# Second MLP: the seven products of a pair in one run, accumulated in two PSUM banks

**Trace summary.** How to read it: one execution, slowest core, us unless ns; L and a number is a source line. 1 busy time by engine, 2 the same in 40 slices (tenths; PEclk the granted TensorE clock), 3 DMA queues, 4 the chain that set the end, 5 groups by cost and what they waited for, 6 DMA issues and landing times.

```text
span 814.9 us, 12604 instructions
## 1 busy us (share of the span) xinstructions
PE 806.9 (99%) x4994; PEld 714.9 (88%) x4994; DVE 535.8 (66%) x790; ACT 357.0 (44%) x539; POOL 151.1 (19%) x215
## 2 busy tenths in 40 slices
PE   8999999999999999999999999999999999999998
PEld 7999999888888888888889888888998999899996
DVE  6766655554545545445647788878777777877775
ACT  4544433434334333334344455456445445535534
POOL 4432244403340431304420111120000000000000
PEclk9999999999999999999999999999999999999999
DMA  7653365434342443327763274398324366522402
GB/s 259 216 165 109 117 211 181 144 104 158 127 165 81 140 133 115 118 90 262 264 217 136 91 252 162 129 369 312 144 91 157 116 254 234 222 91 98 174 0 78
DMA packets 41593, 132.16 MB, mean 162 GB/s; under 512 B 7104, under 2 KB 10944, under 8 KB 41536
## 3 DMA queue, kind: packets, MB, share of 16 engines
q1 hardware_dynamic: 29088, 83.38, 28.4%
q0 software_dynamic: 12448, 47.98, 17.2%
HBM read 91.49 MB, written 35.91 MB: 156 GB/s over the span
## 4 chain that ended last, share of the span: by engine, by line
PE 96%; DMA 1%; DVE 1%; SPq 1%; ACT 1%; issue 0%; ACTq 0%
PE psum L1297 8%; PE psum L1298 8%; PE psum L1296 8%; PE psum L1159 8%; PE psum L1160 8%; PE psum L1161 8%; PE psum L1146 8%; PE psum L1274 7%; PE psum L1272 7%; PE psum L1273 7%; PE psum L1147 7%; PE psum L1148 7%; PE psum L1103 1%; PE psum L1069 1%; SPq L438 1%; DMA pool_words<-kT 1%
## 5 line engine op out<-in xcount | busy, mean ns | idle before, releaser
L821 DVE TENSOR_TENSOR pool_words<-psum,pool_words 128x512 f32<-128x512 f32 (+1 forms) x80 | 51.0, 637 | 128.7 <-ACT pool_words L560 128.7
L1159 PE MATMUL psum<-g_hi,w_hi 128*128 128x512 f32 (+1 forms) x320 | 117.8, 368 | 1.1 <-DMA pool_words<-pool_words 1.1
L1161 PE MATMUL psum<-g_hi,w_lo 128*128 128x512 f32 (+1 forms) x320 | 117.6, 367 | 0.0
L1160 PE MATMUL psum<-g_lo,w_hi 128*128 128x512 f32 (+1 forms) x320 | 117.5, 367 | 0.0
L1146 PE MATMUL psum<-x_hi,w_hi 128*128 128x512 f32 (+1 forms) x300 | 111.9, 373 | 0.0
L1148 PE MATMUL psum<-x_hi,w_lo 128*128 128x512 f32 (+1 forms) x300 | 110.3, 368 | 0.0
L1147 PE MATMUL psum<-x_lo,w_hi 128*128 128x512 f32 (+1 forms) x300 | 110.2, 367 | 0.0
L560 ACT ACTIVATE pool_words<-psum 128x512 f32<-128x512 f32 (+1 forms) x80 | 44.3, 553 | 148.5 <-PE psum L1148 140.2
L1273 PE MATMUL psum<-w_lo,w_hi 128*128 128x384 f32 x288 | 97.0, 337 | 0.0
L1274 PE MATMUL psum<-w_hi,w_lo 128*128 128x384 f32 x288 | 97.0, 337 | 0.0
L1272 PE MATMUL psum<-w_hi 128*128 128x384 f32 x288 | 96.6, 335 | 0.0
(11 more groups left out here) (123 smaller groups left out, 1514.5 us busy)
## 6 DMA issues: line engine op xcount, KB each, us to landing
w_hi<-s_hi SPq DMA_DIRECT2D x24, 896.0 KB, 4.6
w_lo<-s_lo SPq DMA_DIRECT2D x24, 896.0 KB, 6.7
pool_words<-w_out POOLq DMA_DIRECT2D x28, 256.0 KB, 4.3
w_hi<-t_hi SPq DMA_DIRECT2D x18, 384.0 KB, 5.6
w_lo<-t_lo SPq DMA_DIRECT2D x18, 384.0 KB, 6.2
pool_words<-w POOLq DMA_DIRECT2D x20, 256.0 KB, 4.0
pool_words<-qT SPq DMA_DIRECT2D x18, 256.0 KB, 4.1
pool_words<-kT SPq DMA_DIRECT2D x18, 256.0 KB, 5.0
```

Of the source, the lines that this page charges most:

```text
L1159: pe.matmul(ps, w_hi[:, 1, cols], g_hi[:, s, here], start=f == 0, stop=False)
L1160: pe.matmul(ps, w_hi[:, 1, cols], g_lo[:, s, here], start=False, stop=False)
L1161: mm = pe.matmul(ps, w_lo[:, 1, cols], g_hi[:, s, here], start=False, stop=f == FT - 1)
```

**Old kernel.**

| | before |
| --- | --- |
| time, median of 3 (lowest to highest) | 816.29 us (816.22 to 816.89) |
| span of the profiled execution | 814.9 us |
| PE busy | 806.9 us (99%) |
| PEld (weight load) busy | 714.9 us (88%) |
| DVE busy | 535.8 us (66%) |
| ACT busy | 357.0 us (44%) |
| share of PE in the chain that ended last | 96% |

**Reference program.**

```python
def _attn_ref(q, k, v):                      # q, k, v: (4, 8, 576, 64)
    ...
    scores = scale * np.matmul(q_c, k_c.transpose(0, 1, 2, 4, 3))   # chunks of 64
    ...
    out = np.matmul(attn, v_c)
    return out.reshape(B, H, S, D).astype(np.float32)
...
def _moe_ref(x, w_in, w_out):                # x 2304x512, w_in 512x2048, w_out 2048x512
    h = x @ w_in
    g = h - np.tanh(h)
    return (g @ w_out).astype(np.float32)
...
def _moe2_ref(x, w_in, w_out):               # same shapes
    h = x @ w_in
    sp = np.where(h > 20.0, h, np.log1p(np.exp(np.minimum(h, 20.0))))
    g = h * np.tanh(sp)
    return (g @ w_out).astype(np.float32)
...
def reference(**kwargs):
    ...
    attn_out = _attn_ref(**attn_kwargs)
    ...
    x = np.ascontiguousarray(attn_out.transpose(0, 2, 1, 3)).reshape(B * S, H * D)
    x = _moe_ref(x=x, **moe_kwargs)
    return _moe2_ref(x=x, **moe2_kwargs)
```

**Change tried.** From pair 2 on TensorE does the seven products of a pair without a break, in the order M1, M2, M6, M5, M7, M3, M4, and then the 12 triples. M1, M6, M7 and M4 add up in bank 6 (one accumulation, read in between), M5 and M3 in bank 7 behind M2. ScalarE copies the partial sums after M1, M6, M5 and M4; VectorE does three additions a pair (after M2, M7, M3) where it did six. The activations of the two units of a pair run side by side behind M4, and their end reaches into the next pair. The special handling of the last two units in halves is gone.

```diff
@@ constants
-TRIPLES_AFTER = (2, 2, 1, 1, 1, 3, 2)
-TRIPLES_IN_RUNS = (0, 4, 0, 4, 0, 4, 0)
-RUN_PAIRS = range(10, ALL_PAIRS - 1)
-LAST_UNITS = 2 * ALL_PAIRS - 2
+FIRST_RUN = 2
+RUN_ORDER = (M1, M2, M6, M5, M7, M3, M4)
+IN_FIRST_BANK = (M1, M6, M7, M4)
+RUN_STARTS, RUN_STOPS = (M1, M2, M5), (M4, M2, M3)
@@ product_ps
-            at = {0: (6, 7, 4, 5, 6, 7, 7), 1: (4, 5, 6, 7, 6, 7, 7)}.get(pair, (6, 7, 6, 7, 6, 7, 7))
+            if pair >= FIRST_RUN:
+                return bank[6 if i in IN_FIRST_BANK else 7][:, 0:HALF_TOKENS]
+            at = ((6, 7, 4, 5, 6, 7, 7), (4, 5, 6, 7, 6, 7, 7))[pair]
@@ GpSimd, add_tokens (M4)
-                    pool.tensor_tensor(b21, b22, b21, ALU.subtract).then_inc(token_sums, 1)
+                    pool.tensor_tensor(b21, b21, b22, ALU.subtract).then_inc(token_sums, 1)
@@ ScalarE
+            def keep_part(pair, i):
+                act.wait_ge(product_ready, 7 * pair + RUN_ORDER.index(i) + 1)
+                if i == M4:
+                    to = c_words[:, 0, 0, :]
+                else:
+                    to = u_words[:, (M1, M6, M5).index(i), :]
+                act.activation(to, product_ps(pair, i), ACT.Copy).then_inc(part_kept, 1)
...
+            for pair in range(FIRST_RUN, ALL_PAIRS):
+                seam = pair // PAIRS - 1 if pair % PAIRS == 1 and pair > PAIRS else None
...
+                keep_part(pair, M1)
+                unit_hi(2 * pair - 1)
+                keep_part(pair, M6)
+                keep_part(pair, M5)
...
+                keep_part(pair, M4)
+                if seam is not None:
+                    keep_out(seam, 0)
+                u_exp(2 * pair)
...
+                u_exp(2 * pair + 1)
...
+                inverse(2 * pair)
+                inverse(2 * pair + 1)
+                unit_hi(2 * pair)
+            unit_hi(2 * ALL_PAIRS - 1)
@@ VectorE
+            def take_sum(pair, i):
+                to, part, kept = {M2: (c_words[:, 1, 0, :], 0, 1), M7: (c_words[:, 0, 1, :], 2, 3), M3: (c_words[:, 1, 1, :], 1, 2)}[i]
+                dve.wait_ge(product_ready, 7 * pair + RUN_ORDER.index(i) + 1)
+                dve.wait_ge(part_kept, parts_before(pair) + kept)
+                if i == M2:
+                    dve.wait_ge(gate_done, 2 * pair)
+                dve.tensor_tensor(to, u_words[:, part, :], product_ps(pair, i), ALU.add).then_inc(sums_taken, 1)
...
+            for pair in range(FIRST_RUN, ALL_PAIRS):
...
+                gate_product(2 * pair - 1)
+                if pair > FIRST_RUN:
+                    unit_lo(2 * pair - 2)
+                take_sum(pair, M2)
+                unit_lo(2 * pair - 1)
+                take_sum(pair, M7)
+                take_sum(pair, M3)
...
+                clamp(2 * pair)
...
+                clamp(2 * pair + 1)
+                square_term(2 * pair)
...
+                square_term(2 * pair + 1)
...
+                gate(2 * pair)
+                gate_ratio(2 * pair + 1)
@@ TensorE, product
                     if i == M1:
-                        pe.wait_ge(sums_taken, 6 * (pair - 1) + 4)
+                        if pair == FIRST_RUN:
+                            pe.wait_ge(sums_taken, sums_before(pair) - 2)
+                        else:
+                            pe.wait_ge(part_kept, parts_before(pair))
+                    if i == M2:
+                        pe.wait_ge(sums_taken, sums_before(pair))
                     if i == M6:
-                        pe.wait_ge(sums_taken, 6 * pair)
+                        pe.wait_ge(part_kept, parts_before(pair) + 1)
+                    if i == M5:
+                        pe.wait_ge(sums_taken, sums_before(pair) + 1)
                     if i == M7:
-                        pe.wait_ge(m1_kept, pair + 1)
+                        pe.wait_ge(part_kept, parts_before(pair) + 2)
+                    if i == M3:
+                        pe.wait_ge(part_kept, parts_before(pair) + 3)
                     if i == M4:
-                        pe.wait_ge(sums_taken, 6 * pair + 1)
...
+                        pe.wait_ge(sums_taken, sums_before(pair) + 2)
@@ TensorE, order
-            for pair in range(2, ALL_PAIRS):
-                triple = 0
-                for i in range(7):
+            for pair in range(FIRST_RUN, ALL_PAIRS):
+                if pair == FIRST_RUN:
+                    for j in range(OUT_TILES):
+                        y2(2 * pair - 3, j)
+                for i in RUN_ORDER:
                     product(pair, i)
-                    for _ in range((TRIPLES_IN_RUNS if pair in RUN_PAIRS else TRIPLES_AFTER)[i]):
-                        y2(2 * pair - 3 + triple // OUT_TILES, triple % OUT_TILES)
-                        triple += 1
+                for u in range(2 * pair - (2 if pair == FIRST_RUN else 3), 2 * pair - 1):
+                    for j in range(OUT_TILES):
+                        y2(u, j)
```

More of the change, by code:

```diff
@@ L249, in product_ps, with parts_before, sums_before @@
         def product_ps(pair, i):
-            at = {0: (6, 7, 4, 5, 6, 7, 7), 1: (4, 5, 6, 7, 6, 7, 7)}.get(pair, (6, 7, 6, 7, 6, 7, 7))
+            if pair >= FIRST_RUN:
+                return bank[6 if i in IN_FIRST_BANK else 7][:, 0:HALF_TOKENS]
+            at = ((6, 7, 4, 5, 6, 7, 7), (4, 5, 6, 7, 6, 7, 7))[pair]
             return bank[at[i]][:, 0:HALF_TOKENS]
+        def parts_before(pair):
+            return 4 * (pair - FIRST_RUN)
+        def sums_before(pair):
+            return 6 * FIRST_RUN + 3 * (pair - FIRST_RUN) if pair >= FIRST_RUN else 6 * pair
         def attention_banks(t):
@@ L493, in _ @@
                 if pair % PAIRS == PAIRS - 1 and pair + 1 < ALL_PAIRS:
-                    for i in range(7):
-                        sp.wait_ge(product_ready, 7 * pair + i + 1)
+                    for at, i in enumerate(RUN_ORDER):
+                        sp.wait_ge(product_ready, 7 * pair + at + 1)
                         load_tokens(pair // PAIRS + 1, i)
@@ L661, in unit_hi @@
                 act.activation(unit_words(g_hi, x_hi, u), work_b[u % 2], ACT.Copy).then_inc(unit_hi_done, 1)
[L663 to L670, removed]
             def keep_m1(pair):
@@ L682, in keep_out @@
                 act.activation(out_sb[:, j, :], y2_ps[j], ACT.Copy).then_inc(out_kept_act, 1)
-            act.preload_act_table_set("natural_log_exp_and_others")
[L685 to L708, removed]
+            def keep_part(pair, i):
[5 more added lines that the diff above has]
+                act.activation(to, product_ps(pair, i), ACT.Copy).then_inc(part_kept, 1)
+            act.preload_act_table_set("natural_log_exp_and_others")
+            for pair in range(FIRST_RUN):
                 if pair > 0:
                     u_exp(2 * pair - 1)
-                if 1 < pair < ALL_PAIRS or pair == 0:
+                if pair == 0:
                     keep_m1(pair)
[L713 to L719, removed]
                 if pair > 0:
@@ L722, in _ @@
                     inverse(2 * pair - 1)
-                if pair == 1:
                     keep_y(GROUPS - 1)
                     keep_m1(pair)
[L726 to L729, removed]
                     unit_hi(2 * pair - 1)
+                u_exp(2 * pair)
[3 more added lines that the diff above has]
+                if pair == FIRST_RUN:
+                    u_exp(2 * pair - 1)
+                    unit_hi(2 * pair - 2)
+                    inverse(2 * pair - 1)
+                keep_part(pair, M1)
+                unit_hi(2 * pair - 1)
+                keep_part(pair, M6)
+                keep_part(pair, M5)
                 if pair in LATE_STEP_AT:
@@ L734, in _ @@
                     split_w2_out_hi(LATE_SPLIT_AT[pair])
-                if pair < ALL_PAIRS:
-                    u_exp(2 * pair)
-                    inverse(2 * pair)
+                keep_part(pair, M4)
+                if seam is not None:
+                    keep_out(seam, 0)
+                u_exp(2 * pair)
+                if seam is not None:
+                    keep_out(seam, 2)
+                u_exp(2 * pair + 1)
+                if seam is not None:
+                    keep_out(seam, 4)
+                inverse(2 * pair)
+                inverse(2 * pair + 1)
+                unit_hi(2 * pair)
+            unit_hi(2 * ALL_PAIRS - 1)
             for j in range(1, OUT_TILES, 2):
@@ L900, in clamp @@
                 pair = u // 2
-                dve.wait_ge(sums_taken, 6 * pair + (6 if u % 2 else 5))
+                if pair >= FIRST_RUN:
+                    dve.wait_ge(gate_done, u - 1)
+                    dve.wait_ge(sums_taken, sums_before(pair) + (3 if u % 2 else 2))
+                    if u % 2 == 0:
+                        dve.wait_ge(part_kept, parts_before(pair) + 4)
+                else:
+                    dve.wait_ge(sums_taken, 6 * pair + (6 if u % 2 else 5))
                 dve.tensor_scalar(work_a[u % 2], c_half(u), SOFTPLUS_LINEAR, None, ALU.min).then_inc(min_done, 1)
             def square_term(u):
```

(98 more changed lines are left out.)

20 lines of the change are left out of this document (2 added, 18 removed).

**Estimate beforehand.** The prediction took TensorE to bound the kernel where the change acts: 816.3 us, less 1.5 for fewer switches, plus about 1 for tighter waits, gives about 815.8 us, range 812.5 to 820.0.

**Effect.** New time over old: 1.0063, so slower.

| | before | after |
| --- | --- | --- |
| time, median of 5 (lowest to highest) | 816.86 us (816.22 to 817.49) | 821.52 us (821.25 to 822.67) |
| ratio to before, 95% interval | | 1.0063 (1.0053 to 1.0073) |
| span of the profiled execution | 814.9 us | 819.6 us |
| PE busy | 806.9 us | 804.7 us |
| DVE busy | 535.8 us | 503.5 us |

The account below looks back on a forecast made before the run.

Parts of the forecast that it names:

- TensorE bounds the kernel there: From 500 us on, where the change acts, TensorE sets the pace; the only wait on its side is 0.3 us.
- The gain: Fewer switches between products and triples, six a pair in about nine pairs, two in thirteen: 0 to 2.4 us, 1.5 taken.
- The feared wait: At banks VectorE empties, 0.1 us left; if the semaphore takes longer, 0.1 to 0.2 us lost per pair, about 820 us.
- The two seams: Places where output copies were to make the activation chain behind M4 late by about 0.4 us.
- the 1 us of losses in the sum: Total taken for the tighter waits the change adds, set against the 1.5 us gain: about 1 us.
- the activation chain behind M4: Six ScalarE passes, then VectorE passes, ending about 1.6 us into the next pair, before M2 is taken at 2.3 us.
- The end: The last units: 18 triples, 12.3 us, to cover an activation chain of about 10 us.

**Why the prediction was wrong.**

The main cause of the 4.7 us: TensorE waits for activations that come late at the start of the new order. A wait of 4.2 us in pair 3, 1.4 us lost at half clock behind it and 0.7 to 1.1 us in each of pairs 5, 6 and 8 make 8.4 us; the longer runs of one kind of matmul give 3.7 us back. With unit 3's six triples brought forward behind pair 2 and the late steps put where they hold nobody, the same scheme took 811.85 us, 0.47% less than the kernel before, where the changed kernel takes 0.63% more.

- TensorE bounds the kernel there and had no wait before. Right: 0.3 us of waits before, and every microsecond lost by the change is one in which TensorE stood still or ran at half clock.
- The gain was put at 0 to 2.4 us, 1.5 taken, with a stretch of 12 triple matmuls "perhaps 0.03 us" above its pace. Mis-sized: such a stretch took 2.761 us, 0.04 us above the 0.2267 us each at which the matmuls go further into a stretch, and the products lose a little too; a pair went from 15.73 us (seven switches back and forth) or 15.65 us (three) to 15.52, which over 9 and 13 pairs is 3.6 us; what is left of the 8.4 us once the measured 4.7 are taken off is 3.7. Mixing pairs 10 to 22 of the kernel before as finely as its first pairs cost 1.2 us, the same effect in the other direction.
- The feared wait, a bank with one product's time (1.05 us) to be emptied, was put at 0.1 us of room and was called the strongest way to a slower kernel, of about 820 us. The size of the room was right and the fear wrong: where nothing else was late, M5 followed in step, without a gap, in every pair from 9 to 23. The time came out near the 820 us named there, but by another mechanism; that is luck.
- The two seams were to make the chain late by about 0.4 us each, most of the 1 us of losses in the sum. In the trace nothing waits behind either seam.
- The step that failed: the activation chain behind M4 "ends about 1.6 us into the next pair, before M2 is to be taken". It was worked out for a pair with 12 triples behind it and nothing else on VectorE, and used for all 22 pairs. For pair 20 it is right to the tenth (the lo part of the first unit ended 1.6 us into the next pair's products); in pair 3 that part ended 7.6 us in. Two things in the kernel say otherwise. Pair 2 has only 6 triples behind it, since unit 1's go ahead of it: the cover is 4.1 us shorter, against 0.7 us of room in VectorE's part of the chain. With 12 triples there (unit 3's brought forward) the kernel took 816.19 us, 5.3 us less (4.8 us less from the second MLP's first product on). And in pairs 2 to 8 VectorE has a late token step ahead of the chain, in pairs 2 to 5 a weight split too, which delays pair 2's by about 0.3 us.
- What no step of the prediction had: when the late step ends, GpSimd starts a token sum of 1.8 to 2.2 us, and the clamp, which has its operands in SBUF, stands still until that sum is over. The clamp took 2.1 to 2.2 us instead of 0.56 in pairs 2, 4, 5 and 7. In the kernel before it is held in the same way, up to 1.84 us, but TensorE had no wait there; by the program's order a unit is further from its use in that kernel, which no run tests apart. With the sums cut down to next to nothing the kernel took 817.07 us; with all of them done, but at a time when VectorE adds from PSUM, 816.58 us. The Trainium skill, "SBUF — State Buffer", section "Who interferes with whom", states that VectorE and GpSimd share one pair of SBUF ports and that it is an exclusive lock, and the traces agree in both directions: a gate product that met the sum took 2.45 us instead of 0.96, and the sum that met one took 2.60 us instead of 1.84.
- Nor did it have the clock. After 4 us without a matmul the granted clock was 0.50 for 3.3 us, the lower of its two levels, and matmuls came 0.32 us apart instead of 0.17. Filling the wait with 23 useless matmuls kept the clock at 1.00 and made the kernel 1.2 us faster by the medians, 0.6 us by the traces: of the 1.4 us that the slow matmuls lose, about 0.8 us had covered another wait, for VectorE's sum of M2.
- The end was predicted to have room (18 triples for a chain of 10 us). Right, and generous: with 16 triples there, 10.9 us, nothing waited, and the unit was ready 1.1 us before its use.

**What to carry to other kernels.**

Where a change moves work from beside a chain to behind it, check the chain's cover at its shortest place, the first and the last turn and every turn that carries extra work, not at the typical one: here 18 of 22 pairs waited for nothing, and one cost 5.6 us. A wait of microseconds on TensorE can be dearer than it is long, since the clock falls behind it; how much dearer depends on what else would have waited, and is seen only when the wait is filled. In this kernel GpSimd's sum was best started under VectorE additions that read PSUM; moved elsewhere on the same chain, it only picked another victim. And where a median and its trace disagree, look at the granted clock of each execution: the one that was profiled may not be like the rest.

**What the runs showed of the hardware.**

- GpSimd's 128x768 sum took 1.84 us beside VectorE additions from PSUM, and also where a clamp started behind it; 2.2 us when a two-input weight split (0.69 us) had started 0.17 us before it; and 2.60 us when a gate product (0.96 us) had started 0.03 us before it. So it was held only by a two-input operation that was there first. Additions with one PSUM operand kept their 0.56 us inside it; a clamp (one SBUF input, 0.56 us) was held to 2.2 us and a two-input product (0.96 us) to 2.45 us. The Trainium skill, "GPSIMD Engine Reference", section "1. Specifications", names as contending the VectorE instructions in a 2-port performance mode and those with two SBUF inputs. The product is of the second kind, and the trace agrees. That the clamp is of the first no run shows directly; its pace fits, 768 columns in 0.56 us where the product takes 0.96 us.
- Waits of 2.5 and 0.8 us close together (with the sums cut down) brought the clock down as one of 4.2 us did, to 0.57 on the mean from 475 to 479 us, and so did waits of 2.25 and 0.8 us (late steps among the products). Waits of 2.1 and 0.8 us (three triples moved) did not in the profiled execution; four of the six executions of that kernel show a lower mean clock, 0.996 to 0.998, so near that length it went either way.
- Matmuls that follow a switch between 384 and 512 columns start a few ns later each, 0.2327 us apart in stretches of three, where 0.2278 is the mean of 36. A stretch of 12 and one of 36 stand the same 0.04 us above 0.2267 us each, so the loss is spent within the first dozen. Over a pair that is 0.2 us between the finest mix and a single run.
- A bank was emptied by VectorE with 0.12 us to spare ahead of the next weight load and TensorE lost nothing by it, in pairs 9 to 23.
